# Router logits carried as extra value columns in the last two attention heads, and a reordered first group of expert products

## The diff under test

Heads 14 and 15 get eight more value columns: in round 13 TensorE transposes the raw values of both heads, multiplies them by the expert vectors of that head's 64 columns, and ScalarE puts the results beside the values. The ones column moves to column 72. `times_v` keeps its 104 columns, so the shares of heads 14 and 15 in the logits come out of it. VectorE scales them and adds them, with a GpSimd term for rows without a key, to the logits of the first 384 columns. The transposes, copies and matmuls after the last head are gone. In round 15 the logits' tiles stand one place earlier, and the last of them before the last `times_v`. The last head's `x_tok` is written after the expert pick. `window(0)` waits for the high parts of the rows alone; its first group of 12 matmuls does the eight with high rows first and the four with low rows last.

```diff
-VW = D + 2
+VW = D + E + 2
+DC = D + E
...
+                if r == LAST - 2:
+                    sp.wait_ge(lo_ready, 2 * HEADS)
+                    for i in range(2):
+                        sp.dma_start(q_raw[i][:], v_heads[LAST + i]).then_inc(values_in, 16)
...
+                if n >= LAST:
+                    pool.tensor_tensor(fill_lg[n - LAST][:], v_mean[s][:, None, D:DC].to_broadcast([P, NT, E]),
+                                       lost[u][:, :, None].to_broadcast([P, NT, E]), ALU.mult).then_inc(fill_lg_ready, 1)
...
+            def values_turned(i):
+                act.wait_ge(ve_full, 2 * i + 1)
+                if i == 0:
...
+                act.activation(x_t[i][:, 0:3, :], t0[:, 0:3 * P].rearrange("p (a t) -> p a t", a=3),
+                               ACT.Copy).then_inc(ve_free, 1)
+
+            def values_by_expert(i):
+                act.wait_ge(ve_full, 2 * i + 2)
+                act.activation(v_in_sb[(LAST + i) % 4][:, :, D:DC],
+                               t0[:, 3 * P + 2 * E:3 * P + 2 * E + NT * E].rearrange("p (t e) -> p t e", t=NT),
+                               ACT.Copy).then_inc(ve_free, 1)
...
-            act.wait_ge(xt_full, TT + 1)
-            act.wait_ge(lg_done, TT)
-            act.activation(x_t[0][:, 0:3, :], x_turned[0][:, 0:3 * P].rearrange("p (j t) -> p j t", j=3),
-                           ACT.Copy).then_inc(xt_last_act, 1)
...
+                if n == LAST:
+                    link(dve.tensor_tensor(lg_two[:], o_tiles[:, :, D:DC], weight[:, :, None].to_broadcast([P, NT, E]), ALU.mult))
+                    dve.wait_ge(fill_lg_ready, 1)
+                    link(dve.tensor_tensor(lg_two[:], lg_two[:], fill_lg[0][:], ALU.add))
+                if n < HEADS - 1:
+                    take_output(n)
...
+                if r == HEADS - 1:
+                    dve.wait_ge(fill_lg_ready, 2)
+                    link(dve.tensor_tensor(lg_two[:], lg_two[:], fill_lg[1][:], ALU.add))
+                    dve.wait_ge(lg_done, TT)
+                    dve.tensor_copy(lg_all[:, 0:NT, :], lg_ps[:, 0:NT, :])
+                    link(dve.tensor_tensor(lg_all[:, NT:TT, :], lg_ps[:, NT:TT, :], lg_two[:], ALU.add))
                 token_major(r)
...
+            link(dve.tensor_tensor(lg_head[:], o_tiles[:, :, D:DC], weight[:, :, None].to_broadcast([P, NT, E]), ALU.mult))
+            link(dve.tensor_tensor(lg_all[:, NT:TT, :], lg_all[:, NT:TT, :], lg_head[:], ALU.add))
...
             dve.tensor_tensor(pick[:], desc8, by_expert(first), ALU.is_equal).then_inc(pick_ready, 1)
-            dve.tensor_tensor(lgd[:], lg_ps, by_expert(lmax), ALU.subtract)
+            take_output(HEADS - 1)
+            dve.tensor_tensor(lgd[:], lg_all[:], by_expert(lmax), ALU.subtract)
...
+            def turn_values(i):
+
+                if i == 0:
+                    pe.wait_ge(t0_free, operand_bank(HEADS - 1)[3] + 7)
+                    pe.wait_ge(emb_ready, 1)
+                    pe.wait_ge(values_in, 32)
+                    for h in range(2):
+                        pe.transpose(t0[:, 3 * P + h * E:3 * P + (h + 1) * E], emb_two[:, h, :, :].rearrange("e a d -> e (a d)"),
+                                     cst[0:E, C_ID:C_ID + E])
+                else:
+                    pe.wait_ge(ve_free, 2)
+                for a in range(3):
+                    last = pe.transpose(t0[:, a * P:(a + 1) * P], q_raw[i][:, 2 * a * D:2 * (a + 1) * D], ident)
+                last.then_inc(ve_full, 1)
+
+            def project_values(i):
+                pe.wait_ge(ve_free, 2 * i + 1)
+                for a in range(3):
+                    at = 3 * P + 2 * E + 2 * E * a
+                    last = pe.matmul(t0[:, at:at + 2 * E], x_t[i][:, a, :], en_two[:, i, :], start=True, stop=True,
+                                     skip_group_check=True)
+                last.then_inc(ve_full, 1)
...
+                if r == HEADS - 1: early(r, 0)
                 times_v(r, 0)
-                early(r, 0)
+                early(r, 1 if r == HEADS - 1 else 0)
...
                 times_v(r, 4)
-                early(r, 5)
+                if r == LAST - 1: project_values(1)
+                if r < HEADS - 1: early(r, 5)
+                else: logits(TT - 1)
                 for n in masked(r): masked_scores(n, 5)
                 times_v(r, 5)
-            logits(TT - 1)
-            pe.wait_ge(x_done, HEADS)
-            pe.wait_ge(xt_taken, TT)
-            for half in range(2):
-                for i in range(3):
-                    last = pe.transpose(x_turned[half][:, i * P:(i + 1) * P], x_tok[:, NT + 3 * half + i, DM - P:DM], ident)
-                last.then_inc(xt_full, 1)
...
-                    last = pe.matmul(pair[:, 1, j * E:(j + 1) * E], x_t[half][:, i, :], en_t[:, KD - 1, :],
-                                     start=False, stop=True, skip_group_check=True)
-            last.then_inc(lg_full, 1)
...
+            def up_high_first(slots):
+
+                to = bank[0][:, 0:W]
+                at = [kk * (F // 2) for kk in range(KD)]
+                for part in range(2):
+                    for kk in range(KD):
+                        pe.matmul(to, w_part(slots, part)[:, at[kk]:at[kk] + P], xt_hi[:, kk, :],
+                                  start=(part == 0 and kk == 0), stop=False)
+                pe.wait_ge(sx_lo, 2)
+                for kk in range(KD):
+                    pe.matmul(to, w_part(slots, 0)[:, at[kk]:at[kk] + P], xt_lo[:, kk, :], start=False, stop=(kk == KD - 1))
...
-                pe.wait_ge(sx_lo, 2 * g + 2)
+                first = isinstance(g, int) and g == 0
+                if first:
+                    pe.wait_ge(sx_hi, 2)
+                else:
+                    pe.wait_ge(sx_lo, 2 * g + 2)
```

More of the change, by code:

```diff
@@ L142, in build @@
         gate = sb("gate", [P, TT], F32)
+        lg_all = sb("lg_all", [P, TT, E], F32)
         ssq = sb("ssq", [P, TT], F32)
@@ L224, in build @@
         cent = sba("cent", [P, D], F32)
-        emb = sba("emb", [E, DM], F32)
-        junk = sba("junk", [P, DM], F32)
+        emb, junk = g_sb[0:E, :], a_sb
         nrm = sba("nrm", [P, 16], F32)
@@ L247, in build @@
         weight = sba("weight", [P, NT], F32)
-        v_sum = [sba(f"v_sum{i}", [P, D], F32) for i in range(2)]
-        v_mean = [sba(f"v_mean{i}", [P, D], F32) for i in range(2)]
+        v_sum = [sba(f"v_sum{i}", [P, DC], F32) for i in range(2)]
+        v_mean = [sba(f"v_mean{i}", [P, DC], F32) for i in range(2)]
+        emb_two = sba("emb_two", [E, 2, 2, D], F32)
+        en_two = sba("en_two", [P, 2, 2 * E], F32)
+        fill_lg = [sba(f"fill_lg{i}", [P, NT, E], F32) for i in range(2)]
+        lg_head = sba("lg_head", [P, NT, E], F32)
+        lg_two = sba("lg_two", [P, NT, E], F32)
         v_fill = sba("v_fill", [P, NT, D], F32)
@@ L291, in build @@
         xt_full, xt_taken = sem("xt_full"), sem("xt_taken")
-        xt_last_act, xt_last_dve = sem("xt_last_act"), sem("xt_last_dve")
+        emb_ready = sem("emb_ready")
+        values_in = sem("values_in")
+        ve_full, ve_free = sem("ve_full"), sem("ve_free")
+        fill_lg_ready = sem("fill_lg_ready")
         ssq_done, root_done, exp_sum = sem("ssq_done"), sem("root_done"), sem("exp_sum")
-        lg_done, lg_full, lg_shifted = sem("lg_done"), sem("lg_full"), sem("lg_shifted")
+        lg_done, lg_shifted = sem("lg_done"), sem("lg_shifted")
         pick_ready, rank_full, ranks_kept = sem("pick_ready"), sem("rank_full"), sem("ranks_kept")
@@ L397, in valid @@
             return 0 <= n < HEADS
+        LAST = HEADS - 2
         block = whole.enter_context(nc.Block())
@@ L515, in _ @@
             sp.wait_ge(lo_ready, 2 * HEADS)
+            sp.wait_ge(ve_full, 4)
             load_expert(0, 0, 0, (1, 2, 3))
@@ L585, in make_fill @@
                     pool.wait_ge(x_done, n)
-                link(pool.tensor_tensor(v_fill[:], v_mean[s][:, None, :].to_broadcast([P, NT, D]),
+                link(pool.tensor_tensor(v_fill[:], v_mean[s][:, None, 0:D].to_broadcast([P, NT, D]),
                                         lost[u][:, :, None].to_broadcast([P, NT, D]), ALU.mult))
+                if n >= LAST:
+                    pool.tensor_tensor(fill_lg[n - LAST][:], v_mean[s][:, None, D:DC].to_broadcast([P, NT, E]),
+                                       lost[u][:, :, None].to_broadcast([P, NT, E]), ALU.mult).then_inc(fill_lg_ready, 1)
             def fill_lost(n):
@@ L698, in v_means @@
                     act.wait_ge(x_done, n - 1)
-                act.activation(v_mean[n % 2][:], t1[:, 0:D], ACT.Copy, scale=1.0 / S).then_inc(t1_free, 1)
+                cols = slice(0, DC if n >= LAST else D)
+                act.activation(v_mean[n % 2][:, cols], t1[:, cols], ACT.Copy, scale=1.0 / S).then_inc(t1_free, 1)
+            def values_turned(i):
+                act.wait_ge(ve_full, 2 * i + 1)
+                if i == 0:
+                    for half in range(2):
```

(84 more changed lines are left out.)

## The program it belongs to

```python
# attention: B=2, H=8, S=768, D=64, 16 clusters
mask = q_assign[:, :, :, None] == k_assign[:, :, None, :]
scores = scale * np.matmul(q, k.transpose(0, 1, 3, 2))
scores = np.where(mask, scores, -1000000000.0)
scores = scores - np.max(scores, axis=-1, keepdims=True)
attn = np.exp(scores)
attn = attn / (np.sum(attn, axis=-1, keepdims=True) + 1e-09)
attn_out = np.matmul(attn, v)
x = attn_out.transpose(0, 2, 1, 3).reshape(B * S, H * D)       # 1536 x 512
# experts: E=8, 512 -> 1024 -> 512
en = expert_emb / (np.linalg.norm(expert_emb, axis=-1, keepdims=True) + 1e-06)
logits = xn @ en.T / tau                                       # xn: rows of x over their norm
expert_idx = np.argmax(logits, axis=1)
for e in range(E):
    mask = expert_idx == e
    h = np.maximum(x[mask] @ w1[e], 0.0)
    out[mask] = gate_w[mask, None] * (h @ w2[e])
# gated block: 512 -> 1536 -> 512
result = ((out @ w_a) * (out @ w_b)) @ w_out
```

## Baseline

| What | Value |
|---|---|
| Time, median of 3 runs | 856.94 us |
| Profiled execution: its time / its span | 858.68 us / 856.8 us |
| Mean granted TensorE clock over the span | 0.977 |
| TensorE busy | 815.2 us (95%) |
| VectorE / ScalarE / GpSimd busy | 423.0 / 285.3 / 120.7 us |
| Chain that ended last: share on PE / DVE | 90% / 4% |

### One profiled run, no edit

How to read it: one execution, slowest core, us unless ns; L and a number is a source line. 1 busy time by engine, 2 the same in 40 slices (tenths; PEclk the granted TensorE clock), 3 DMA queues, 4 the chain that set the end, 5 groups by cost and what they waited for, 6 DMA issues and landing times.

```text
span 856.8 us, 13231 instructions
## 1 busy us (share of the span) xinstructions
PE 815.2 (95%) x5451; PEld 739.1 (86%) x5451; DVE 423.0 (49%) x696; ACT 285.3 (33%) x497; POOL 120.7 (14%) x111
## 2 busy tenths in 40 slices
PE   5989999999999999579999999999999999999996
PEld 4779999999999999469999999988888888888885
DVE  6667776667777652567555555634213111221111
ACT  3212333333233343445555555533213111211111
POOL 1002211112221010113333330000001000010001
PEclk9989999999999999679999999999999999999998
DMA  4312222222222243077777667530001000010001
GB/s 122 82 44 70 68 57 52 61 59 54 66 72 50 56 145 114 18 242 221 214 200 215 200 199 238 181 124 1 1 0 50 1 1 0 1 50 1 0 1 49
DMA packets 58239, 72.37 MB, mean 84 GB/s; under 512 B 17800, under 2 KB 40192, under 8 KB 58176
## 3 DMA queue, kind: packets, MB, share of 16 engines
q1 hardware_dynamic: 54944, 63.71, 25.6%
q0 software_dynamic: 2784, 7.58, 2.9%
q10 hardware_dynamic: 448, 0.19, 0.1%
HBM read 57.24 MB, written 6.30 MB: 74 GB/s over the span
## 4 chain that ended last, share of the span: by engine, by line
PE 90%; DVE 4%; DMA 2%; issue 2%; POOL 1%; ACT 0%; SPq 0%; POOLq 0%; ACTq 0%; DVEq 0%
PE bank L1394 14%; PE bank L1638 8%; PE bank L1639 8%; PE bank L1640 8%; PE pair L1348 5%; PE pair L1597 3%; PE pair L1599 3%; PE pair L1598 3%; PE bank L1317 3%; PE bank L1325 2%; PE first_pair L1378 2%; PE first_pair L1380 2%; PE first_pair L1657 2%; PE first_pair L1658 2%; PE first_pair L1656 2%; PE bank L1657 2%
## 5 line engine op out<-in xcount | busy, mean ns | idle before, releaser
L1394 PE MATMUL bank<-v_sb,prob 128*128 128x104 f32 x1152 | 144.8, 276 | 0.0
L1394 PEld LDWEIGHTS bank<-v_sb,prob 128*128 128x128 f32 x1152 | 140.5, 193 | 0.2
L960 DVE TENSOR_REDUCE neg_max<-pair 128x1 f32<-128x768 f32 x93 | 88.7, 954 | 67.1 <-PE pair L1348 67.1
L1265 DVE TENSOR_TENSOR g_sb<-bank,a_sb 128x512 f32<-128x512 f32 x36 | 24.9, 691 | 187.5 <-PE bank L1640 187.5
L1638 PE MATMUL bank<-x_hi,wt 128*128 128x512 f32 x288 | 112.1, 389 | 1.7 <-issue 1.7
L1640 PE MATMUL bank<-x_hi,wt 128*128 128x512 f32 x288 | 112.1, 389 | 0.0
L1639 PE MATMUL bank<-x_lo,wt 128*128 128x512 f32 x288 | 112.0, 389 | 0.0
L682 ACT ACTIVATE prob<-first_pair 128x384 f32<-128x384 f32 x128 | 59.2, 490 | 132.4 <-PE first_pair L1380 132.4
L1027 DVE TENSOR_TENSOR wt<-w_raw,wt 128x2048 fp32r<-128x2048 f32 x41 | 93.6, 2287 | 15.7 <-ACT wt L717 15.7
L717 ACT ACTIVATE wt<-w_raw 128x2048 fp32r<-128x2048 f32 x41 | 78.2, 1909 | 0.5 <-issue 0.5
L1597 PE MATMUL pair<-ht_hi,wt 128*128 128x240 f32 x256 | 71.3, 279 | 0.0
(11 more groups left out here) (244 smaller groups left out, 1602.3 us busy)
## 6 DMA issues: line engine op xcount, KB each, us to landing
w_raw<-in_moe_w_dram SPq DMA_DIRECT2D x32, 1024.0 KB, 7.8
q_raw<-in_q_dram SPq DMA_DIRECT2D x16, 192.0 KB, 2.4
k_raw<-in_k_dram SPq DMA_DIRECT2D x16, 192.0 KB, 2.5
v_sb<-in_v_dram SPq DMA_DIRECT2D x16, 192.0 KB, 3.0
qb<-qa SPq DMA_DIRECT2D x16, 192.0 KB, 2.6
kc<-kd SPq DMA_DIRECT2D x16, 192.0 KB, 2.6
w_raw<-in_moe_w_a_dram SPq DMA_DIRECT2D x3, 1024.0 KB, 5.3
w_raw<-in_moe_w_b_dram SPq DMA_DIRECT2D x3, 1024.0 KB, 8.1
```

The lines of the kernel that those rows point to most:

```text
L960: dve.tensor_reduce(neg_max[n % 2][:, t:t + 1], masked_in(n, t)[:, :, 0:HALF], AX.XY, ALU.max, negate=True).then_inc(mx_done, 1)
L1394: last = pe.matmul(o_ps[:, t * VW:t * VW + VZ], prob[s][:, j, t * P:(t + 1) * P], v_in_sb[u][:, j, :], start=(j == 0 and t == 0), stop=(j ...
```

## Forecast, written ahead of the run

TensorE bounds the rounds before 346 us and the windows after 372 us, one serial chain the time between. 5.1 - 2.4 + 0.65 = 3.3 us, less some tenths, gives 853.7 us, range 852.3 to 855.6 us.

## Timing with the edit

The kernel needs nearly the same time, 0.29% less.

The changed kernel takes 853.89 us (median of 20 runs, 850.81 to 856.81), the kernel before 857.05 us (20 runs, 854.50 to 859.85). The ratio is 0.9971, 95% interval 0.9959 to 0.9983: 3.2 us less, with 1.5 to 3.5 us covered by the interval.

The account below looks back on a forecast made before the run.

Parts of the forecast that it names:

- The cut: Chain from the last product to the maximum: 6.34 us becomes about 1.2 us, removing 5.1 us.
- The output behind the pick: Last head's output, 0.56 us, moves behind the pick, where VectorE waits for TensorE's ranks, and should hide.
- The fill, the store of the rows and ScalarE's squares: After the last head: these end later against the chain but still ahead of the gather; no size given.
- Round 13: TensorE gets eight transposes and six matmuls of about 0.12 us each (0.36 us for three): 1.7 us added.
- the last tile's logits: Before the last product on TensorE: these logits now stand ahead of it, costing 0.75 us.
- The waits in the round: Round 13: TensorE's waits for the row maxima may absorb some of the added 1.7 us.
- ScalarE's copies: Round 13: ScalarE has room for its added copies, so no wait for them was expected.
- the rival that had TensorE stall for 5 us: Round 13: added copies delay exponentials and round 14's weight copy, giving 858.8 us; chance of slower by over 0.2%: 0.05.
- The window's start: First window starts on the high parts, at 371.29 instead of 372.00 us: 0.65 us off.
- The half clock there starts and ends with it: First window: the half-clock stretch shifts along with the earlier start; no separate size given.
- some tenths off for work added in earlier rounds: Earlier rounds: added VectorE and queue work takes some tenths of a us from the 3.3 us gain.

## Afterwards

### Why the prediction was right, and where its sum was off

**The outcome.** Forecast 853.7 us (852.3 to 855.6) and faster; measured 853.89 us, ratio 0.9971, interval 0.9959 to 0.9983. The main cause is the one forecast: the stretch from the sums of the last head to the maximum of the logits fell from 6.31 us to 1.12 us, on a chain with nothing beside it, and TensorE paid 3.3 us of extra work before it (2.42 us in round 13, 0.87 us in rounds 14 and 15). With the logit columns alone, and the window's order as it was, the kernel took 854.53 us against 856.67 us (interval of the ratio 0.9959 to 0.9996).

**The cut, forecast 5.1 us, measured 5.19 us.** The six transposes, two copies and six matmuls (twelve instructions), GpSimd's fill and the output left the path; one multiply and one add of 48 columns came in, 0.21 us each. With the output and the fill put back ahead of the maximum the stretch was 2.78 us, and 1.57 of those 1.66 us reached the gathered rows. The rest of the cut is the transposes, copies and matmuls. 1.3 us of it exists only because the granted clock was down, which the forecast did not separate: when TensorE's waits were filled with small matmuls, it stayed at 1.00 and the old stretch took 5.05 us. At full clock the change is then worth 1.4 us (853.07 against 851.65 us with both kernels filled, and as much by the stages of their traces), not 2.6 us. About half of the net gain is work taken out of a stretch at half clock.

**The output behind the pick hides, as forecast.** VectorE reaches the comparison with the ranks 1.20 us after the pick in both kernels. The fill, the store of the rows and ScalarE's squares, which the forecast put later but still ahead of the gather, delay nothing either: from the maximum to the first gathered rows on TensorE it is 13.88 us in both.

**Round 13, forecast 1.7 us, measured 2.42 us.** This is the step that missed: "eight transposes and six matmuls of about 0.12 us each". A float32 transpose is one instruction of about 0.12 us, but a float32 product is two: the rows for the three products of one head say x6, and 0.83 and 0.76 us. The row of the last tile's logits, which the forecast itself priced at 0.75 us, already said x6 for three products. The Trainium skill, "FP8 and Floating Point Precision", section "TensorE Precision Notes", says that true FP32 takes 4 passes through the array. The trace agrees in so far as a product costs more than one instruction; it shows two per product, and not how many passes each of them makes. The waits in the round absorbed none of it, 0.69 us before and after. With this work done twice the round grew by another 2.1 us, of which 0.68 and 0.67 us were the products of the two heads, and the kernel took 857.48 us, no longer under the 856.67 us of the kernel before.

**ScalarE's copies make no wait, as forecast.** Round 13 grew by what TensorE's instructions take, and the rival that had TensorE stall for 5 us did not come about (its 858.8 us should have read 858.7, 5 us over the 853.7).

**The last tile's logits, forecast 0.75 us, measured 0.87 us** over rounds 14 and 15; 0.1 us of it is in round 14.

**The window's start, forecast 0.65 us, measured 0.69 us.** The first product follows the high parts after 0.05 us instead of 0.74 us. Alone on the kernel before it took the time from 856.67 to 856.62 us with an interval of plus or minus 1.7 us, so in the time it is not shown.

**"The half clock there starts and ends with it" did not hold.** After the first product the granted clock needed 4.9 us in the kernel before to come back, 3.1 us in the changed one, and 3.1 to 5.7 us in the four unfilled variants. The kernels with the new order of the products have anything from 3.1 to 5.3 us. So the earlier start does not by itself end the half clock sooner, and no run shows the difference to belong to the change. The Trainium skill, "TensorE: Matmul & The Clock Gate", Part 1, says that the array's clock is gated to half when TensorE has been idle and given back when it is busy; the traces agree: 0.50 from the maximum to the window's first product in the changed kernel, where TensorE was busy for 4.64 of 17.38 us, and 1.00 there in the two filled kernels.

**The sum.** The terms that are the change's own come to 5.19 + 0.69 - 2.42 - 0.87 = 2.6 us, where 3.3 us were forecast, and the median moved by 3.2 us. The forecast took some tenths off for work added in earlier rounds; there the opposite was seen. From the sums of head 6 to those of head 10 the three kernels without logit columns took 75.57 to 75.73 us, the five with them 74.40 to 74.93 us, 1.0 us less on average, where the stretch's work is the same. Part of the difference is TensorE waiting for the mask rows' transfer to land before it starts masked scores (0.3 to 0.8 us in the three, 0 to 0.3 us in the five). Why it lands sooner was not tried; the tensors' places in memory differ, among other things. So the point came out as close as it did because a cost priced 0.7 us too low and an unforeseen gain of 1 us met, which is luck; and with an interval of 1.5 to 3.5 us the measurement could not have told 2.6 from 3.3 us.

**The 5.9 us between the two profiled executions** are 2.6 us of the change, 1.9 us before round 13 (the 1.1 us that head 0 to 12 take less, and 0.8 us before head 0, where a dip of the granted clock to 0.55 fell into one and not the other), 0.7 us in the arrival of the gather's second half, and 0.7 us after the window started. The half clock explains that last part by an estimate: it ended 1.8 us sooner after the first product, and at half clock the window's matmuls start 0.21 us apart, at full clock 0.11 us, so 0.9 us.

### What to carry to other kernels

A linear result of an accumulation's output (here the router's logits) can ride along as extra columns of that accumulation when the moving operand has padding; the price is paid in a full engine's stream, and the gain is every link that stood between the accumulation and the decision. Count a float32 product as two TensorE instructions and a float32 transpose as one, from the x-count at the end of a row of the timeline, before pricing such columns. Ask of every link that is cut at which clock it ran: a part of its length may be the clock's. Where a kernel scatters by several microseconds, cut both traces at the same events: a part of 0.7 us that no timing could resolve stood plainly between two neighbouring rows.

### What the runs showed of the hardware that was not expected

- With TensorE's waits of the router filled with small bf16 matmuls, the kernel before went from 856.03 to 853.07 us (ratio 0.9963, interval 0.9943 to 0.9982): no useful work was removed, only the granted clock kept at 1.00, where it had been 0.50 for 27.3 us (349.6 to 376.9 us).
- The second half of the first gather was turned 1.33 to 2.57 us after the first in seven of the profiles, in kernels whose transfers there are the same; no cause was found.
- Before head 0's sums are read, the same first rounds took 63.1 to 67.7 us over the eight profiles, nearly as much as the 5 to 6 us by which a kernel's runs differ. The granted clock dips at different places early in the kernel, or not at all, but the dips do not order these times: the shortest, 63.1 us, had the clock at 0.50 from 20 to 30 us, and 66.2 us had no dip. The cause stays open.
